# Attention feeding two MLPs on one core: earlier copies of turned banks, a second phi buffer, early weight splits and staggered activations

### What is the reference?

```python
scores = scale * np.matmul(q, k.transpose(0, 1, 3, 2))       # B, H, S, D = 4, 8, 576, 64; then the causal mask
a = np.exp(scores - scores.max(-1, keepdims=True))
a /= a.sum(-1, keepdims=True) + 1e-09
local = np.matmul(a, v)
q_p = np.where(q > 0, q, np.exp(q) - 1.0) + 1.0              # phi
mem_out = np.einsum('bhsd,bhde->bhse', q_p, M_prev) / (np.einsum('bhsd,bhd->bhs', q_p, z_prev)[..., None] + 1e-06)
g = 1.0 / (1.0 + np.exp(-beta))[None, :, None, None]
x = g * mem_out + (1 - g) * local                            # then reshaped to 2304 tokens x 512
h = x @ w_in                                                 # first MLP, 512 -> 2048 -> 512
x = np.where(h >= 1, h, np.where(h <= -1, 0.0, (h + 1) ** 2 / 4.0)) @ w_out
h = x @ w2_in                                                # second MLP, the same sizes
out = (np.maximum(h, 0.0) + alpha * np.minimum(h, 0.0)) @ w2_out
```

### What was edited?

On ScalarE, the copies of transposed banks (`prT_out` 1, 2, 4, 5 and `phi_out`) stand ahead of exponentials that they followed. phi has two buffers, `make_phi` of VectorE is issued earlier, for the pair after next, and `make_norm` stands ahead of `rest_of_x`. GpSimd takes `negatives` before the work on k, and from pair 4 on both weight chunks of a pair are split before `times_norm`. The three early activations are interleaved by one, and the rounding of the second MLP's first input is spread over more tiles.

```diff
--- before.py
+++ after.py
@@ -186,7 +186,7 @@
             k_lo = [sb(f"k_lo{i}", [P, 2, S], F32R) for i in range(2)]
             q_nat = sb("q_nat", [P, KT, 2, D])
             expneg = sb("expneg", [P, KT, 2, D])
-            phi = sb("phi", [P, KT, 2, D])
+            phi = [sb(f"phi{i}", [P, KT, 2, D]) for i in range(2)]
             phi_z = expneg
             phiT = [sb(f"phiT{i}", [P, S]) for i in range(2)]
             z_row = sb("z_row", [P, 2, D])
@@ -377,12 +377,12 @@
                     pool.wait_ge(s_phi, p + 1)
                     if p > 0:
                         pool.wait_ge(s_qlo, 2 * p + 2)
-                    pool.tensor_tensor(phi_z[:], phi[:], z_row[:].unsqueeze(1).to_broadcast([P, KT, 2, D]),
+                    pool.tensor_tensor(phi_z[:], phi[p % 2][:], z_row[:].unsqueeze(1).to_broadcast([P, KT, 2, D]),
                                        ALU.mult).then_inc(s_phiz, 1)
 
                 def times_norm(p):
                     pool.wait_ge(s_norm, 4 * (p + 1))
-                    pool.tensor_tensor(phi[:], phi[:], norm_gate[:, 0:2 * KT].rearrange("p (t a) -> p t a", a=2)
+                    pool.tensor_tensor(phi[p % 2][:], phi[p % 2][:], norm_gate[:, 0:2 * KT].rearrange("p (t a) -> p t a", a=2)
                                        .unsqueeze(3).to_broadcast([P, KT, 2, D]), ALU.mult).then_inc(s_phin, 1)
 
                 def scale_k(p):
@@ -404,6 +404,7 @@
                 def rest_of_q(p):
                     pool.wait_ge(s_qhi, p + 2)
                     pool.wait_ge(s_neg, p + 1)
+                    pool.wait_ge(s_klo, 2 * p + 2)
                     for a in range(2):
                         if a:
                             pool.wait_ge(s_qlo, 2 * p + 1)
@@ -423,24 +424,26 @@
                 negatives(0)
                 for p in range(-1, PAIRS):
                     first, last = chunks(p)
+                    early = last if p >= HP else min(first + 1, last)
                     if live(p + 1):
                         times_z(p + 1)
-                    if first < last:
-                        split_w(first)
+                    for f in range(first, early):
+                        split_w(f)
                     if p < 0:
                         scale_k(1)
                         rest_of_k(1)
                     if live(p + 1):
                         times_norm(p + 1)
                     if live(p + 2):
+                        negatives(p + 2)
                         if p >= 0:
                             scale_k(p + 2)
                             rest_of_k(p + 2)
-                        negatives(p + 2)
-                    if first < last:
-                        split_w(first + 1)
-                        pool.wait_ge(s_wlo, last)
+                    for f in range(early, last):
+                        split_w(f)
                     if live(p + 2):
+                        if early < last:
+                            pool.wait_ge(s_wlo, last)
                         rest_of_q(p + 2)
 
             def attend_scalar(act):
@@ -521,13 +524,13 @@
                     if here:
                         prT_out(p, 0)
                         filled(p, -1)
+                        prT_out(p, 1)
                         exps(p, 7)
-                        prT_out(p, 1)
-                        exps(p, 8)
                         if p == 0:
                             phi_out(0)
                             tails_out(-1)
                         prT_out(p, 2)
+                        exps(p, 8)
                         filled(p, 0)
                         if two_ahead:
                             round_k(p + 2)
@@ -536,32 +539,33 @@
                     if here:
                         round_x(p, 0)
                         prT_out(p, 3)
+                        prT_out(p, 4)
                     if ahead:
                         exps(p + 1, 1)
                     if here:
                         filled(p, 1)
-                        prT_out(p, 4)
+                        prT_out(p, 5)
                     if ahead:
                         exps(p + 1, 2)
-                    if not here:
+                    if here:
+                        filled(p, 2)
+                        if ahead:
+                            phi_out(p + 1)
+                    else:
                         round_k(p + 2)
                     if ahead:
                         exps(p + 1, 3)
                     if two_ahead:
                         round_q(p + 2)
                     if here:
-                        prT_out(p, 5)
-                        filled(p, 2)
-                        if ahead:
-                            phi_out(p + 1)
                         tails_out(p)
+                    if two_ahead:
+                        exp_neg(p + 2)
                     if ahead:
                         exps(p + 1, 4)
                         exps(p + 1, 5)
                     if here:
                         round_x(p, 1)
-                    if two_ahead:
-                        exp_neg(p + 2)
                     if ahead:
                         exps(p + 1, 6)
 
@@ -592,9 +596,9 @@
 
                 def make_phi(p):
                     dve.wait_ge(s_expneg, p + 1)
-                    if p > 0:
-                        dve.wait_ge(s_turn, USE["tail", p - 1] + 1)
-                    dve.scalar_tensor_tensor(phi[:].rearrange("p t a d -> p (t a d)"),
+                    if p > 1:
+                        dve.wait_ge(s_turn, USE["tail", p - 2] + 1)
+                    dve.scalar_tensor_tensor(phi[p % 2][:].rearrange("p t a d -> p (t a d)"),
                                              q_nat[:].rearrange("p t a d -> p (t a d)"), 0.0,
                                              expneg[:].rearrange("p t a d -> p (t a d)"),
                                              ALU.max, ALU.add).then_inc(s_phi, 1)
@@ -647,22 +651,20 @@
                 rest_of_first_q(0)
                 rest_of_first_q(1)
                 for p in range(-1, PAIRS):
-                    here, ahead = live(p), live(p + 1)
+                    here, ahead, two_ahead = live(p), live(p + 1), live(p + 2)
                     if here:
                         lows(p, 7)
                         normalise(p, 6)
-                        if ahead:
-                            make_phi(p + 1)
                         lows(p, 8)
                         normalise(p, 7)
                     if ahead:
                         lows(p + 1, 0)
                     if here:
                         normalise(p, 8)
+                        if ahead:
+                            make_norm(p + 1)
                         rest_of_x(p, 0)
                     if ahead:
-                        if here:
-                            make_norm(p + 1)
                         lows(p + 1, 1)
                         if not here:
                             make_phi(p + 1)
@@ -672,6 +674,8 @@
                             if i == 3 and not here:
                                 make_norm(p + 1)
                         normalise(p + 1, 4)
+                    if two_ahead:
+                        make_phi(p + 2)
                     if here:
                         rest_of_x(p, 1)
                     if ahead:
@@ -727,7 +731,7 @@
                     pe.wait_ge(s_phin, p + 1)
                     after(pe, s_turn_sb, use - 1)
                     for t in range(KT - 1):
-                        mm = pe.transpose(turn(use)[:, t * P:t * P + P], phi[:, t].rearrange("p a d -> p (a d)"),
+                        mm = pe.transpose(turn(use)[:, t * P:t * P + P], phi[p % 2][:, t].rearrange("p a d -> p (a d)"),
                                           ident[:])
                     mm.then_inc(s_turn, 1)
 
@@ -739,7 +743,7 @@
                         pe.wait_ge(s_scaled, NT * p + NT)
                         mm = pe.transpose(turn(use)[:, 0:P], prob[:, PROB_AT[NT] - P:PROB_AT[NT]], ident[:])
                     if live(p + 1):
-                        mm = pe.transpose(turn(use)[:, P:2 * P], phi[:, KT - 1].rearrange("p a d -> p (a d)"),
+                        mm = pe.transpose(turn(use)[:, P:2 * P], phi[(p + 1) % 2][:, KT - 1].rearrange("p a d -> p (a d)"),
                                           ident[:])
                     mm.then_inc(s_turn, 1)
 
@@ -1082,7 +1086,8 @@
                     copy_h(act, n)
                     if FROM <= n < FROM + EARLY:
                         square(act, n - FROM)
-                        round_g(act, n - FROM)
+                    if FROM < n <= FROM + EARLY:
+                        round_g(act, n - FROM - 1)
                 square(act, EARLY)
                 square(act, EARLY + 1)
                 for n in range(EARLY, NH):
@@ -1094,8 +1099,8 @@
                         y1_out(k - 1)
                     if a_turn(n):
                         split_a_hi(act, (n - 2 * FT) // 2)
-                    if k == BLOCKS - 1 and f in (8, 9, 10, 11):
```

(15 more changed lines are left out.)

### What does the profiler show before the change?

One profiled execution on the slowest core, in us unless ns is written; L12 is line 12 of the kernel. 1 busy time (PEld: TensorE's weight loads), 2 busy tenths in 40 slices (PEclk: granted clock), 3 DMA queues, 4 the chain that ended last, 5 costly groups with the idle time before them and its releaser, 6 DMA issues.

```text
span 1072.0 us, 14512 instructions
## 1 busy us (share of the span) xinstructions
PE 1015.6 (95%) x5328; PEld 824.4 (77%) x5328; DVE 561.4 (52%) x1197; ACT 426.4 (40%) x883; POOL 282.5 (26%) x251
## 2 busy tenths in 40 slices
PE   4767999899999999989999999999999999999998
PEld 3545777677777778888988887888888888888897
DVE  6676666466666630036577878433433443353443
ACT  5665665466656542244466554111211211211121
POOL 6667556444344306400022234500000000000000
PEclk9897999899999999999999999999999999999999
DMA  5433454334433116533254434200100100010010
GB/s 190 139 106 122 135 165 154 105 116 129 137 117 125 55 50 198 181 103 94 87 176 154 149 99 128 60 1 1 40 1 1 40 1 1 1 40 1 1 40 20
DMA packets 49126, 92.71 MB, mean 86 GB/s; under 512 B 5536, under 2 KB 13728, under 8 KB 49056
## 3 DMA queue, kind: packets, MB, share of 16 engines
q1 hardware_dynamic: 49056, 91.78, 26.9%
HBM read 68.17 MB, written 23.59 MB: 86 GB/s over the span
## 4 chain that ended last, share of the span: by engine, by line
PE 73%; DMA 2%; DVE 2%; ACT 2%; issue 1%; POOL 0%; SPq 0%; ACTq 0%; POOLq 0%
PE psum L1046 18%; PE psum L1027 18%; PE psum L1024 14%; PE psum L173 14%; DMA h_in<-spill 2%; PE psum L720 2%; PE psum L710 2%; PE psum L769 1%; PE psum L762 1%; PE psum L703 1%; PE psum L752 1%; DVE part L917 1%; DVE h_in L929 1%; ACT q_hl L454 1%; DVE g_lo L940 1%
## 5 line engine op out<-in xcount | busy, mean ns | idle before, releaser
L935 ACT ACTIVATE g_hi<-h_in 128x512 fp32r<-128x512 f32 (+1 forms) x160 | 93.7, 585 | 349.6 <-PE psum L1027 268.8
L940 DVE TENSOR_TENSOR g_lo<-h_in,g_hi 128x512 fp32r<-128x512 f32 (+1 forms) x160 | 109.3, 683 | 153.7 <-ACT g_hi L935 153.7
L173 PE MATMUL psum<-x_hi,wa_hi 128*128 128x512 f32 (+1 forms) x320 | 124.7, 390 | 9.0 <-POOL wa_lo L418 4.6
L173 PE MATMUL psum<-x_lo,wa_hi 128*128 128x512 f32 (+1 forms) x320 | 126.6, 396 | 0.0
L1024 PE MATMUL psum<-g_hi,wb_hi 128*128 128x512 f32 (+1 forms) x320 | 118.4, 370 | 3.3 <-ACT g_hi L935 1.5
L173 PE MATMUL psum<-x_hi,wa_lo 128*128 128x512 f32 (+1 forms) x320 | 121.5, 380 | 0.0
L463 ACT ACTIVATE psum<-psum,low 128x128 f32<-128x128 f32 (+1 forms) x144 | 76.0, 528 | 111.2 <-DVE low L621 110.7
L1024 PE MATMUL psum<-g_lo,wb_hi 128*128 128x512 f32 (+1 forms) x320 | 117.7, 368 | 0.0
L1024 PE MATMUL psum<-g_hi,wb_lo 128*128 128x512 f32 (+1 forms) x320 | 117.7, 368 | 0.0
L1046 PE MATMUL psum<-x_hi,wa_lo 128*128 128x512 f32 (+1 forms) x320 | 117.7, 368 | 0.0
L1046 PE MATMUL psum<-x_lo,wa_hi 128*128 128x512 f32 (+1 forms) x320 | 117.7, 368 | 0.0
(11 more groups left out here) (99 smaller groups left out, 1866.5 us busy)
## 6 DMA issues: line engine op xcount, KB each, us to landing
spill<-stage SPq DMA_DIRECT2D x64, 256.0 KB, 3.3
h_in<-spill SPq DMA_DIRECT2D x64, 256.0 KB, 2.6
q_raw<-in_qT SPq DMA_DIRECT2D x15, 640.0 KB, 4.2
k_raw<-in_kT SPq DMA_DIRECT2D x15, 576.0 KB, 4.2
w_stage<-in_w_out SPq DMA_DIRECT2D x32, 256.0 KB, 2.8
q_nat<-in_q_nat SPq DMA_DIRECT2D x16, 320.0 KB, 3.0
v_nat<-in_v_nat SPq DMA_DIRECT2D x16, 320.0 KB, 4.2
w_in_stage<-in_w_in SPq DMA_DIRECT2D x16, 256.0 KB, 3.0
```

The costliest lines, as they stand in the source:

```text
L173: mm = pe.matmul(hid1(n), w[:, f, c * P:c * P + P], x[:, c, at:at + t], start=step == 0, stop=step == STEPS - 1)
L935: act.activation(g_hi[:, n % G_RING, 0:t], h_in[:, n % H_RING, 0:t], ACT.Copy).then_inc(s_ghi, 1)
L940: dve.tensor_tensor(g_lo[:, n % G_RING, 0:t], h_in[:, n % H_RING, 0:t], g_hi[:, n % G_RING, 0:t].bitcast(F32), ALU.subtract).then_inc(s_gl ...
```

### How long did it take before?

| what | us |
|---|---|
| median of 3 runs (lowest to highest) | 1075.99 (1072.78 to 1076.41) |
| profiled execution, its own time | 1073.78 |
| its span | 1072.0 |
| PE busy | 1015.6 (95%) |
| DVE busy | 561.4 (52%) |
| ACT busy | 426.4 (40%) |
| POOL busy | 282.5 (26%) |

### Did it help?

The edit saved 2.8% of the run time.

The changed kernel takes 1045.18 us (1044.31 to 1048.37, 4 runs) where the kernel before takes 1076.2 us on the same chip: a ratio of 0.9723, with a 95% interval of 0.9693 to 0.9753. The forecast was 1059 us with a range of 1047 to 1071 us: the right way, and about half the size.

A forecast was written before the change was run, and what follows sets the result against it. The prediction took TensorE to set the end, with VectorE the next limit in the early pairs. Its terms, 7 + 7 + 3 = 17 us, took 1076 to 1059 us, with a range of 1047 to 1071 us.

The forecast's parts named there:

- the three places that gave the time: Early-pair copy waits, 7 us; weight chunk wait of pair 7 with its clock, 7; hidden-tile copy waits before the projections, 3.
- I count on 7 of the 18 us: First pairs, without filler: moving ScalarE's copies ahead of exponentials returns 7 of 18.0 us of TensorE waits, VectorE limiting next.
- the waits for copies TensorE's largest there: First pairs: TensorE waits 8.4 us before tail transposes, 4.9 before phi transposes and 4.7 before the values.
- The clock in the early pairs: First pairs: granted TensorE clock read as 0.80, with no separate gain in the sum.
- The weight chunk: Pair 7: the 4.6 us wait goes wholly, most of some 3 us lost to clock 0.90 returns; 7 us together.
- The interleaved activations: Before the projections: 4.4 us in three TensorE waits for hidden-tile copies, of which interleaving should return 3 us.
- count for nothing by themselves: Second phi buffer and moved norm: feed the transposes of phi earlier, priced at no gain by themselves.
- The rival with ScalarE waiting for transposes behind filler matmuls: Scores starve 1 us in each of 12 filled pairs, early pairs gain nothing: about 1088 us; slower by over 0.5%: 0.05.

### Why was the prediction too cautious?

The prediction had the direction right and named the three places that gave the time, and it forecast 17 us where the timed ratio gives 30. Nearly all that is missing lies in one of its three terms, that of the early pairs, the first ones, which have no filler matmuls of the hidden layer between their steps.

**What caused the outcome.** ScalarE's copies of transposed banks stood behind exponentials in its order, and TensorE stood before the next transposes, with the scores that VectorE needed still unissued behind them. With the copies alone moved the kernel took a ratio of 0.9812 (1055.23 us), which is 20 of the 30 us, and its first filler matmul started at 92.2 us in place of 108.9. The early weight splits alone gave 0.9947, the interleaved activations alone 0.9964. These three together gave 0.9709, as much as the whole change with 0.9723.

**The step that failed: "I count on 7 of the 18 us".** The prediction saw 18.0 us of waits for copies in the early pairs and cut them to 7, since VectorE, busy for 21.8 of 34 us, would become the next limit. With the copies alone moved the term measured 16.7 us at the first filler, and the whole kernel took 20 us less, the filled pairs included. The limit exists, but it lies further off. Before, a pair took 20.9 us, and VectorE itself stood for 9.5 us from 24 to 92 us waiting for scores from TensorE; with the copies moved it waited 1.1 us for them. With everything but the copies changed it still waited 10.2 us for them from 8 to 93 us. So this idle time was a consequence of TensorE's waits for the copies, not a second barrier. What VectorE needs is its busy time, here over the three periods after the first pair of the kernel before:

```profile
44.80:107.50 62.70, 44.46 (x298) 33.25 (x298) 44.34 (x129) 39.51 (x97) 43.43 (x38) 0.87 0.39 126
```

That is 44.3 us, or 14.8 us a pair. So the limit that the prediction named would have allowed up to (20.9 - 14.8) x 3 = 18 us in these periods, an estimate from this row, beside a gain in the first pair; 7 us was too low by its own argument. A pair then took 18.2 us, which gave 8.1 us over the three periods, and the first pair ended 8.1 us sooner (36.7 us for 44.8). With the moves of phi as well a pair takes 16.8 us, and VectorE is busy for 33.2 of 36 us.

The prediction also called the waits for copies TensorE's largest there. A wait for VectorE's scaled tiles, 5.7 us in five times, was larger than two of its three, and stayed at 5.7 us with the copies moved.

**The clock in the early pairs was left out of the sum.** The prediction read the granted clock of 0.80 from 76 to 110 us, but priced no gain for it. Up to the first filler the granted clock rose with the copies moved. The kernel before from 8 to 109 us, then the one with the copies alone from 8 to 92 us:

```profile
8.00:109.00 101.00, 71.31 (x427) 52.79 (x428) 69.31 (x200) 60.65 (x147) 69.76 (x58) 0.86 0.41 133
```

```profile
8.00:92.00 84.00, 63.71 (x424) 48.60 (x425) 72.09 (x200) 58.13 (x147) 65.42 (x56) 0.94 0.47 152
```

At 1.2 GHz TensorE spent about 2 x 0.14 x 101 = 28 us before, and 2 x 0.06 x 84 = 10 us with the copies moved. The same matmuls, but for three records, kept TensorE busy for 71.3 us before and 63.7 us after, and its idle time fell from 29.7 to 20.3 us. So of these 17 us 9.4 are less idle time and 7.6 are shorter matmuls, and by this estimate the clock gave at most 7.6 us. No run held the clock fixed while the copies moved, so what each would have given alone stays open.

**The weight chunk: right.** A wait of 4.6 us for the last weight chunk of pair 7 and the low clock behind it were priced at 7 us together. With both chunks split early and nothing else changed the kernel took a ratio of 0.9947 (5.7 us, interval 3.1 to 8.3), and the stretch of the fillers was 7.5 us shorter. The clock had fallen to 0.50 right behind the wait and stayed at 1.00 without it. The Trainium skill, page "TensorE: Matmul & The Clock Gate", Part 1, says that the throttled state is the default and that activity releases it; the trace agrees, with 0.50 from 202 to 205 us behind the wait and 1.00 in the same window without it.

**The interleaved activations: right.** They were to return 3 of the 4.4 us that TensorE waited for copies of hidden tiles. The part alone gave a ratio of 0.9964 (3.9 us, interval 2.5 to 5.3). Those waits fell to 1.2 us. In the whole change a wait of 2.1 us for g_lo ends at 512.8 us, and the clock from 510 to 520 us is 0.83; the part after the last filler is 2.6 us longer than before. This loss does not come from the interleaving, which by itself leaves that part at 600.3 us for 600.0; with the copies alone moved it is 604.6 us. Why work that arrives sooner loses there was not tested.

**The copies in the filled pairs: left out.** From pair 4 on TensorE had waited 2.5 us in nine small waits before the tail transposes. They too are gone with the copies moved, and the stretch of the fillers is 4.3 us shorter. The prediction counted only the early pairs.

**The moves of phi "count for nothing by themselves": right in the sum, wrong in the mechanism.** These are the second buffer and the earlier make_phi, make_norm, negatives and exponential of phi. With everything but the copies the first filler came 6.6 us sooner than before, and the time fell by 18 us, 8 more than the chunks and the activations give alone. So without the copies these moves are worth something. On top of the copies they shorten a pair from 18.2 to 16.8 us, 4.0 us in three periods. They lose 2.9 us again in the first pair, which ends at 40.9 us where it ended at 38.0: phi's exponential for pair 1 stands ahead of the exponentials 4 and 5 of pair 0 and waits for GpSimd, and TensorE stands for 3.99 us behind it where it stood 0.24. At the first filler 0.6 us of the gain is left, and the stretch of the fillers is longer with the moves (351.2 us) than without (347.7). In that stretch TensorE waits 2.2 us in eleven small waits for VectorE's scaled tiles that the kernel without the moves does not have; the rest of the difference stays open.

**The rival with ScalarE waiting for transposes behind filler matmuls** did not come about. It put 1 us more on each of the 12 filled pairs. With the copies alone the stretch of the fillers fell from 363.1 to 358.8 us instead of growing by 12.

### What carries over to other kernels?

Where several engines pass tiles round a loop in fixed orders, idle time of the next engine isn't a measure of how near its limit is: ask what it waits for, and if that is the first engine, the two idle times go together. Divide the busy time of the next engine by the number of rounds to get the shortest period that it could allow, a bound that a kernel need not reach (14.8 us a pair here, and 16.8 measured), and multiply the gain by the rounds. In an engine's queue, put what frees a buffer for the busiest engine ahead of what only prepares later work, and look at the first round on its own: an instruction moved forward for the steady state may wait there for an input that isn't ready.

### What did the runs show of the hardware?

Without a wait of 4.6 us the stretch around it was 7.5 us shorter in the trace, and the kernel 5.7 us faster in time (interval 3.1 to 8.3). TensorE's clock was at 0.50 when that wait ended, and a 128x512 matmul took 0.63 us there where it took 0.40 us without the wait. With the waits of the early pairs, most of them of 1 to 2.5 us, the mean clock from 8 to 109 us was 0.86. With the copies moved it was 0.94 up to the first filler, and the same matmuls kept TensorE busy for 63.7 us in place of 71.3. So in both places the removal of waits went with a higher clock, and the time returned beside the waits themselves belongs in the sum.
